# Vector instructions with at most one tensor operand in SBUF, in a fused mLSTM attention and two-MLP kernel

### What is the reference?

```
for t in range(S):                                   # attention
    m_new = max(f_gate[t] + m, i_gate[t])
    f_stab, i_stab = exp(f_gate[t] + m - m_new), exp(i_gate[t] - m_new);  m = m_new
    C = f_stab * C + i_stab * outer(v[t], k[t])
    n = f_stab * n + i_stab * k[t]
    y[t] = sigmoid(o_gate[t]) * (C @ q[t]) / max(abs(n . q[t]), 1)
h = x @ w_in;  x = (h * sigmoid(1.702 * h)) @ w_out   # first MLP
out = sum_e p[:, e] * (relu(x @ w1[e]) @ w2[e])       # second MLP
```

### What does the change do?

The state update, two instructions over all of `state` (fade by `decay`, then add the increment), becomes four, one for each column block of 42: multiply by a per-partition scalar of `decay` and add the increment from PSUM, in one instruction. In FINISH the product with the gate is written back into PSUM in place of `yatt`, and the last product, one instruction over 320 columns from two SBUF operands, becomes two of 160 columns that read the sums in PSUM and the reciprocal in SBUF. The semaphores `faded` and `num_read` go; TensorE waits for `y_done` where it waited for `num_read`, and the chain within a unit has a fourth link.

```diff
-    LINKS = 3
+    LINKS = 4
@@ TensorE: INTER, and ahead of the last output transpose of a group
                     if not alone:
-                        pe.wait_ge(num_read, u)
+                        pe.wait_ge(y_done, u)
                     elif q >= 2:
-                        pe.wait_ge(num_read, u - 1)
+                        pe.wait_ge(y_done, u - 1)
...
-            pe.wait_ge(num_read, units)
+            pe.wait_ge(y_done, units)
@@ VectorE
             if stage == STATE:
                 dve.wait_ge(inter_done, u + 1)
-                v.tensor_tensor(state[:, :, :], state[:, :, :],
-                                decay[:, dyn(u, 1), :].rearrange("p u j -> p (u j)").unsqueeze(2).to_broadcast([P, HALF, V1]),
-                                ALU.mult).then_inc(faded, 1)
                 dve.wait_ge(state_done, u + 1)
-                dve.wait_ge(faded, u + 1)
-                v.tensor_tensor(state[:, :, :], state_bank(alone)[:, 0:HV].rearrange("p (h d) -> p h d", h=HALF),
-                                state[:, :, :], ALU.add).then_inc(state_full, 1)
+                for j in range(HALF):
+                    last = v.scalar_tensor_tensor(state[:, j, :], state[:, j, :], decay[:, dyn(u, 1), j],
+                                                  state_bank(alone)[:, j * V1:(j + 1) * V1], ALU.mult, ALU.add)
+                last.then_inc(state_full, 1)
             if stage == FINISH:
...
                 dve.wait_ge(og_done, u + 1)
                 for half in range(2):
-                    heads = slice(half * HALF, (half + 1) * HALF)
-                    last = v.scalar_tensor_tensor(yatt[:, heads, :], yatt[:, heads, :], 1.0,
-                                                  num[half][:, 0:HV].rearrange("p (h d) -> p h d", h=HALF)[:, :, 0:D],
+                    last = v.scalar_tensor_tensor(sums[half][:, :, 0:D], yatt[:, halves[half], :], 1.0, sums[half][:, :, 0:D],
                                                   ALU.add, ALU.mult)
-                last.then_inc(num_read, 1)
-                dve.wait_ge(num_read, u + 1)
-                v.tensor_tensor(yatt[:, :, :], yatt[:, :, :], floor[:, :].unsqueeze(2).to_broadcast([P, H, D]),
-                                ALU.mult).then_inc(y_done, 1)
+                link(4, last)
+                for half in range(2):
+                    last = v.tensor_tensor(yatt[:, halves[half], :], sums[half][:, :, 0:D],
+                                           floor[:, halves[half]].unsqueeze(2).to_broadcast([P, HALF, D]), ALU.mult)
+                last.then_inc(y_done, 1)
```

More of the change, by code:

```diff
@@ L199, in build @@
         sem, ("sco_done", "inter_done", "state_done", "num_done", "xT_done"))
-    p_done, faded, state_full, num_read, y_done, xhi_done, xlo_done, unit_chain = map(
-        sem, ("p_done", "faded", "state_full", "num_read", "y_done", "xhi_done", "xlo_done", "unit_chain"))
+    p_done, state_full, y_done, xhi_done, xlo_done, unit_chain = map(
+        sem, ("p_done", "state_full", "y_done", "xhi_done", "xlo_done", "unit_chain"))
     whi_act, whi_pool, wlo_done = map(sem, ("whi_act", "whi_pool", "wlo_done"))
@@ L616, in attention @@
                 dve.wait_ge(inter_done, u + 1)
-                v.tensor_tensor(state[:, :, :], state[:, :, :],
-                                decay[:, dyn(u, 1), :].rearrange("p u j -> p (u j)").unsqueeze(2).to_broadcast([P, HALF, V1]),
-                                ALU.mult).then_inc(faded, 1)
                 dve.wait_ge(state_done, u + 1)
-                dve.wait_ge(faded, u + 1)
-                v.tensor_tensor(state[:, :, :], state_bank(alone)[:, 0:HV].rearrange("p (h d) -> p h d", h=HALF),
-                                state[:, :, :], ALU.add).then_inc(state_full, 1)
+                for j in range(HALF):
+                    last = v.scalar_tensor_tensor(state[:, j, :], state[:, j, :], decay[:, dyn(u, 1), j],
+                                                  state_bank(alone)[:, j * V1:(j + 1) * V1], ALU.mult, ALU.add)
+                last.then_inc(state_full, 1)
             if stage == FINISH:
+                sums = [num[half][:, 0:HV].rearrange("p (h d) -> p h d", h=HALF) for half in range(2)]
+                halves = [slice(half * HALF, (half + 1) * HALF) for half in range(2)]
                 for half in range(2):
-                    heads = slice(half * HALF, (half + 1) * HALF)
                     dve.wait_ge(num_done, 2 * u + half + 1)
-                    last = v.tensor_scalar(floor[:, heads], num[half][:, 0:HV].rearrange("p (h d) -> p h d", h=HALF)[:, :, D],
-                                           1.0, 2.0, ALU.max, ALU.mult)
+                    last = v.tensor_scalar(floor[:, halves[half]], sums[half][:, :, D], 1.0, 2.0, ALU.max, ALU.mult)
                 link(1, last)
                 for half in range(2):
-                    heads = slice(half * HALF, (half + 1) * HALF)
-                    last = v.scalar_tensor_tensor(floor[:, heads], num[half][:, 0:HV].rearrange("p (h d) -> p h d", h=HALF)[:, :, D],
-                                                  -2.0, floor[:, heads], ALU.mult, ALU.max)
+                    last = v.scalar_tensor_tensor(floor[:, halves[half]], sums[half][:, :, D], -2.0, floor[:, halves[half]],
+                                                  ALU.mult, ALU.max)
                 link(2, last)
```

### Where does the old version spend its time?

The page is one execution under the profiler, slowest core; times in us unless marked ns, Lnnn a source line. Parts: engine busy times, 40 slices in busy tenths (PEclk is TensorE's granted clock), DMA queues, the critical chain, the costliest instruction groups (busy, mean ns, idle before and its releaser), DMA issues.

```text
span 657.3 us, 9849 instructions
## 1 busy us (share of the span) xinstructions
PE 613.0 (93%) x3748; PEld 550.0 (84%) x3748; DVE 286.3 (44%) x521; ACT 169.4 (26%) x360; POOL 183.7 (28%) x117
## 2 busy tenths in 40 slices
PE   3775999999999999879999999999999999999998
PEld 2674798897888977769899999999989999999998
DVE  2767354454544555664533333333333333333333
ACT  2353444224433333221211121111111111111120
POOL 3567553332633413665211232032320000000000
PEclk9999999999999999999999999999999999999999
DMA  5594333320230001123010011101110000000012
GB/s 194 190 312 145 85 94 93 94 76 17 92 92 0 0 21 40 77 88 129 1 48 9 32 50 40 38 12 40 49 42 1 1 0 1 1 0 1 1 41 80
DMA packets 11603, 38.25 MB, mean 58 GB/s; under 512 B 1552, under 2 KB 3504, under 8 KB 11568
## 3 DMA queue, kind: packets, MB, share of 16 engines
q1 hardware_dynamic: 11568, 37.75, 17.9%
HBM read 35.68 MB, written 2.06 MB: 57 GB/s over the span
## 4 chain that ended last, share of the span: by engine, by line
PE 62%; issue 18%; DVE 8%; POOL 8%; DMA 2%; ACT 2%; SPq 0%; POOLq 0%; ACTq 0%; DVEq 0%
PE bank L400 10%; PE bank L402 10%; PE bank L401 10%; PE bank L392 7%; PE bank L391 7%; PE bank L393 7%; POOL g_lo L216 4%; PE bank L388 4%; PE bank L389 4%; DVE g_lo L216 2%; DVE yatt L645 2%; POOL qc L783 2%; DVE gbuf L665 1%; ACT gbuf L544 1%; DMA qk<-qk_d 1%
## 5 line engine op out<-in xcount | busy, mean ns | idle before, releaser
L400 PE MATMUL bank<-dn_hi,g_lo 128*128 128x320 f32 x576 | 181.8, 316 | 7.7 <-DVE ysum L673 6.2
L402 PE MATMUL bank<-dn_hi,g_hi 128*128 128x320 f32 x576 | 178.9, 311 | 0.0
L401 PE MATMUL bank<-dn_lo,g_hi 128*128 128x320 f32 x576 | 178.7, 310 | 0.0
L587 ACT ACTIVATE g_hi<-bank 128x512 fp32r<-128x512 f32 x96 | 57.4, 598 | 273.6 <-PE bank L393 273.6
L749 DVE SCALAR_TENSOR_TENSOR g_lo<-bank,g_hi 128x512 fp32r<-128x512 f32 x96 | 66.3, 692 | 119.9 <-ACT g_hi L587 119.7
L400 PEld LDWEIGHTS bank<-dn_hi,g_lo 128*128 128x128 f32 x576 | 108.8, 189 | 11.0 <-DVE ysum L673 6.9
L391 PE MATMUL bank<-xT,up_hi 128*128 128x512 f32 (+1 forms) x288 | 113.1, 393 | 0.0
L392 PE MATMUL bank<-xT,up_lo 128*128 128x512 f32 (+1 forms) x288 | 113.1, 393 | 0.0
L393 PE MATMUL bank<-xT,up_hi 128*128 128x512 f32 (+1 forms) x288 | 112.8, 392 | 0.0
L401 PEld LDWEIGHTS bank<-dn_lo,g_hi 128*128 128x128 f32 x576 | 108.9, 189 | 1.0
L402 PEld LDWEIGHTS bank<-dn_hi,g_hi 128*128 128x128 f32 x576 | 108.9, 189 | 0.0
(11 more groups left out here) (99 smaller groups left out, 574.1 us busy)
## 6 DMA issues: line engine op xcount, KB each, us to landing
up_raw<-up_d SPq DMA_DIRECT2D x12, 768.0 KB, 5.5
dn_raw<-down_d SPq DMA_DIRECT2D x12, 640.0 KB, 4.0
negB<-floors_d SPq DMA_DIRECT2D x12, 512.0 KB, 3.8
kvo<-kvo_d SPq DMA_DIRECT2D x12, 488.0 KB, 6.2
qk<-qk_d SPq DMA_DIRECT2D x24, 160.0 KB
carB<-carries_d SPq DMA_DIRECT2D x24, 80.0 KB
out_d<-acc SPq DMA_DIRECT2D x2, 640.0 KB, 3.3
out_d<-acc SPq DMA_DIRECT2D x4, 160.0 KB, 1.8
```

What stands on the lines that cost most here:

```text
L400: mm(dst[:, 0:DM], g_lo[:, par, f, toks], dn_hi[s][:, f, :], start=f == 0, stop=False)
L401: mm(dst[:, 0:DM], g_hi[:, par, f, toks], dn_lo[s][:, f, :], start=False, stop=False)
L402: last = mm(dst[:, 0:DM], g_hi[:, par, f, toks], dn_hi[s][:, f, :], start=False, stop=f == NF - 1)
L587: go(g_hi[:, j % 2, f, :], UPB[f][:, :], ACT.Relu).then_inc(hi2_done, 1)
```

### What were the times without the change?

| | before |
|---|---|
| time, median of 3 | 659.33 us (658.68 to 659.62) |
| span of the profiled execution, first to last instruction | 657.3 us |
| TensorE busy | 613.0 us (93%) |
| VectorE busy | 286.3 us (44%) |
| ScalarE busy | 169.4 us (26%) |
| GpSimd busy | 183.7 us (28%) |
| HBM | 35.68 MB read, 2.06 MB written, 57 GB/s over the span |

### What was predicted before the run?

VectorE was taken to set the pace in attention alone, TensorE beside the first MLP. Of 17.7 us off the chain, 4.3 + 4.4 = 8.7, up to 11.2, survive; 9.5 us taken gives 649.8 us, range 645.5 to 654.0.

### What happened to the run time?

New time over old: 0.9828, so faster.

| | before | after |
|---|---|---|
| time, median | 659.0 us (657.28 to 659.62) | 647.61 us (645.86 to 648.50) |
| ratio after / before | | 0.9828, 95% interval 0.9805 to 0.9851 |
| span of the profiled execution | 657.3 us | 646.4 us (time 648.19 us) |
| VectorE busy | 286.3 us | 265.0 us |
| TensorE busy | 613.0 us | 611.9 us |

The kernel is 11.4 us faster. First, the VectorE lines that answer to the earlier trace rows, in the groups of instructions of the kernel after (busy us, mean ns; idle before). L619 is the new state update, L636 the gate product, L640 the last product.

A forecast was written before the change was run, and what follows sets the result against it.

The forecast's parts named there:

- The three stalls, 17.7 us on the chain, go: Attention alone, VectorE: 7.1 us goes from unit 0, 5.2 from the fade, 5.4 from unit 2, together 17.7 us.
- The prices, 0.6 and 0.7 us: Attention alone, VectorE: the new last product costs about 0.6 us, the four state instructions about 0.7 us together.
- The 5.2 us that the sum puts on the fade: Attention alone, VectorE: the stretched 5.83 us fade gives 5.2 us of the 17.7 us taken from the chain.
- Not all of it survives: Attention alone: input loads wait for earlier products, so only 8.7 to 11.2 of the 17.7 us reaches the MLP's start.
- unit 2's inputs land some 6.8 us earlier, at 32.3 us: Attention alone: unit 2's inputs, loaded once unit 0's product is done, move from 39.1 to 32.3 us.
- Unit 1's product gains 4.3 us: Attention alone: unit 1's product, waiting on TensorE, gains some 4.3 us, so unit 3's inputs land near 44.2, not 48.47.
- The 41.7 us of a queue that alone sets the landing: Attention alone: unit 3's inputs land at 41.7 us if only the load queue sets it, a gain up to 11.2 us.
- Behind that landing 4.4 us more: From unit 3's inputs to the MLP's start: the old 18 us shrink by 4.4 of unit 2's 5.4 us.
- GpSimd, shifted against the MLP's start, may take back one or two: Around the MLP's start: GpSimd's 6.3 us weight pairs, shifted against it, may cost one or two us of the gain.
- a choice between 8.7 and 11.2: Up to the MLP's start: gain of 8.7 us, or up to 11.2 with the earlier landing; 9.5 us taken.
- The strongest way to slower: Tight MLP passes: PSUM on both sides or four small instructions cost TensorE more, about 662 us; chance of slower 0.03.

### Why was the prediction right?

The main cause of the measured outcome, shown: in the kernel before, VectorE's product of `yatt` with the reciprocal and its fade of the state took both tensor inputs from SBUF and stood still while GpSimd read the weights from SBUF for its subtractions (7.71, 5.83 and 5.96 us, against 0.49 and 0.33 us undisturbed). With one input in PSUM the pair of products takes 0.56 us and the four state instructions 0.76 us, at the same time as GpSimd's subtractions. The MLP starts 9.66 us earlier (56.75 for 66.41 us) and the kernel takes 647.61 us for 659.0. The test without any change of VectorE's instructions: with GpSimd's eight subtractions replaced by fills of nearly the same length, which only write, the kernel before took 648.37 us. A run that kept the whole new form but passed the product's operand through `yatt` in SBUF again took 661.57 us; so it is the operand's place and not the form.

Point by point:

- *The three stalls, 17.7 us on the chain, go.* Right: the longest last product after is 325 ns, the longest state instruction 261 ns. The prices, 0.6 and 0.7 us, came out at 0.56 us and 0.76 us. The 5.2 us that the sum puts on the fade is 5.1 us for the fade alone (5.83 less 0.7), or 5.5 us if the addition behind it is counted too (42.84 to 49.10 us, against 0.76 us); the difference is too small to matter.
- *Not all of it survives, since input loads hang on the products.* Right, and it is what made the forecast fit: of 17.7 us, 9.66 arrived. The step "unit 2's inputs land some 6.8 us earlier, at 32.3 us, and the next wait is that of unit 3's inputs" was right in kind. Unit 0's product was done 6.16 us earlier (25.10 for 31.26 us, of which a stage start 0.97 us later took its share), and unit 2's scores then began at 33.35 us, for 39.15, without a wait for data, directly behind TensorE's own work for unit 1.
- *Unit 1's product gains 4.3 us, so unit 3's inputs land near 44.2 us.* Unit 3's scores began at 43.59 us, for 48.47, 4.9 us earlier where 4.3 were forecast, but this is two errors that nearly cancel, and so in part luck. The product gained only 2.3 us (35.11 for 37.37), because unit 1's own inputs came 1.8 us later in this execution: its scores began at 24.45 us for 22.65. That start lay between 22.65 and 24.70 us in the six profiles, and its inputs are issued before the change can act on them. Against that, from the first issue of unit 3's `qk` load to its scores 7.31 us passed (36.28 to 43.59), where it had been 9.91 (38.56 to 48.47). The weight loads ahead of it had been issued 6.2 us earlier, which may be why; no run isolates it. The 41.7 us of a queue that alone sets the landing was too early.
- *Behind that landing 4.4 us more.* Measured 4.78 us: from unit 3's scores to the MLP's start 17.94 us before, 13.16 after.
- *GpSimd, shifted against the MLP's start, may take back one or two.* It did not: the two passes beside the MLP took 170.24 us before and 170.59 after.
- *The forecast, 649.8 us,* was 2.2 us high. 9.5 us were put on the stage up to the MLP's start, a choice between 8.7 and 11.2, and it gave 9.66 (4.88 up to unit 3's scores and 4.78 behind); some 1.6 us more came between the last attention and the end, where the change touches nothing and the granted clock differs between the profiled executions (0.93 and 0.97 between 260 and 310 us). The four executions of the kernel after show that the clock goes with a difference of this size: the one with a mean granted clock of 1.00 took 645.86 us, the one with 0.994 took 648.50. No run isolates that part.
- *The strongest way to slower,* PSUM on both sides or more instructions in the tight passes, did not come: the passes took 170.59 us for 170.24, and VectorE is idle for more than half of them (busy 78.30 us).

What the prediction did not see is that the two parts need each other. The state update alone made the kernel 3.7 us slower (661.57 us), since unit 3's product then fell on four GpSimd instructions in a row and took 7.09 us right before the MLP. The product alone gave 2.7 us (655.15 us), since three fades stood still, one for 11.50 us. A stall that goes can move the next instruction of the same kind onto the next row of GpSimd reads; with both kinds gone nothing remained to be caught before the MLP.

The Trainium skill, in "SBUF — State Buffer", section "Who interferes with whom", says that a VectorE instruction with two SBUF inputs contends with a GpSimd instruction that reads SBUF, and not with one that only writes it. The traces agree on both: 5.83 us under the subtractions, 0.33 us under the fills. In its section "Summary: rules for kernel authors" the Trainium skill's page "SBUF — State Buffer" says that the second of the two to issue is blocked until the first finishes. Here the wait was often longer than that one instruction: with the product alone changed, a fade that began under one subtraction ended only behind the fifth GpSimd instruction, 11.50 us later. The measurement decides.

### What carries over to other kernels?

Look for a VectorE instruction whose longest duration is many times its shortest for one shape, and lay GpSimd's timeline beside it: if both its tensors lie in SBUF and GpSimd reads SBUF, leave one operand in PSUM, or take a per-partition scalar in place of a tensor, as here; letting GpSimd do its work at another time is a third way, which no run here tried. Change all such instructions of a stage together and judge them together, because removing one stall can move another onto the critical path. Then follow the chain to the next thing that hangs on the sped-up instruction, here the input loads that it releases; that set how much of 17.7 us arrived.

### What did the runs show of the hardware that was not expected?

- VectorE's wait can be for a row of GpSimd instructions and not for one: with the product alone changed, a fade of 0.33 us took 11.50 us, behind five instructions without idle time between them.
- The wait does not always last to the end of the row. That fade ended while the sixth instruction ran, which took 1.18 us in place of 1.09. In the kernel before, unit 3's last product began under a subtraction and ended at 63.90 us, 0.4 us into the next one, which took 3.13 us in place of 2.89. No run shows what decides whether VectorE gets in between two GpSimd instructions.

```profile
60.12 3.43 POOL L770 TENSOR_TENSOR up_lo<-up_raw,up_hi 128x1536 fp32r<-128x1536 f32 x1 [3.39 <-ACT up_hi L563]
...
62.70 1.20 DVE L645 TENSOR_TENSOR yatt<-yatt,floor 128x320 f32<-128x320 f32 x1
63.50 3.13 POOL L770 TENSOR_TENSOR dn_lo<-dn_raw,dn_hi 128x1280 fp32r<-128x1280 f32 x1
```

- GpSimd loses too, but far less. In attention alone its up_lo subtraction took 3.43 us beside a standing VectorE instruction in the kernel before and 3.44 us beside running ones in the kernel after; in the two cases above, where VectorE got in, GpSimd's instruction grew by 0.09 and 0.24 us. Behind the attention, where VectorE still subtracts from two SBUF inputs in both kernels, GpSimd's subtraction of the same size took up to 3.95 us in the kernel after, and 3.49 us (at 297.20 us) once VectorE had none of those left beside it.
- GpSimd's affine selection, which has one SBUF input, belongs to such a row too. The fade that began under a subtraction in the kernel before (42.84 us) ended at 48.67 us, behind the selection (48.49 us), and not behind the last subtraction (47.44 us).

```profile
44.54 2.90 POOL L770 TENSOR_TENSOR dn_lo<-dn_raw,dn_hi 128x1280 fp32r<-128x1280 f32 x1
47.40 1.09 POOL L788 TENSOR_SCALAR_AFFINE_SELECT negB<-negB 128x1024 f32<-128x1024 f32 x1
```
